# Transposing the rows of two expert stages on VectorE instead of TensorE

## What was changed

The rows are loaded by four transfers, one for each quarter of the columns, so that quarter q lies in partitions 32q to 32q+31, with row 32r+p of the tile in partition 32q+p at place r. One VectorE transpose in blocks of 32x32 then gives columns in partitions, in the new SBUF buffer `xq`; partition 32q+i holds column 128q+32c+i for chunk c, and w1 is permuted on the host to match. ScalarE's high part and VectorE's low part read `xq` instead of PSUM. The padding is copied from rows that hold it in DRAM, and its SBUF buffer is now a part of `xb`.

```diff
-        padrow = sb("padrow", [P, ROW])
+        padrow = xb[:, 1, G - 1, :]
-        xa = sb("xa", [P, D])
+        xa = sb("xa", [P, 4, P])
+        xq = sb("xq", [P, KC, P])
+        def rows_load(sp, src, landed):
+            for q in range(4):
+                sp.dma_start(xa[32 * q:32 * q + 32, :, :], src[:, q * P:(q + 1) * P].rearrange("(r p) n -> p r n", p=32)
+                             ).then_inc(landed, 16)
...
-                    sp.dma_start(rows[bass.ds(at, P), :], padrow[:, :]).then_inc(z["fill"], 16)
+                    sp.dma_start(rows[bass.ds(at, P), :], rows[PAD_ROWS:PAD_ROWS + P, :]).then_inc(z["fill"], 16)
...
-                    sp.dma_start(xa[:, :], src[:, 0:D]).then_inc(z["xa"], 16)
+                    rows_load(sp, src, z["xa"])
...
                 def xs_high(t):
                     act.wait_ge(z["x_T"], t + 1)
-                    nc.scalar.copy(xs[:, 0, :, :], ps[:, 0, :].rearrange("p (c t) -> p c t", t=P)
-                                   ).then_inc(z["xs_hi"], 1)
+                    act.wait_ge(z["mm1"], 2 * t)
+                    nc.scalar.copy(xs[:, 0, :, :], xq[:, :, :]).then_inc(z["xs_hi"], 1)
...
             def tensor_part(pe, cnt, tail=None, prev=None):
-                def x_T(t):
-                    pe.wait_ge(z["xa"], 16 * (t + 1))
-                    pe.wait_ge(z["xs_lo"], t)
-                    for c in range(KC):
-                        i = nc.tensor.transpose(ps[:, 0, c * P:(c + 1) * P], xa[:, c * P:(c + 1) * P],
-                                                ident[:, :])
-                    i.then_inc(z["x_T"], 1)
...
                     mm1(x, 0)
                     mm1(x, 1)
-                    if not late_rows:
-                        x_T(g + 1)
...
             def vector_part(dve, cnt, tail=None, prev=None):
+                def x_T(t):
+                    dve.wait_ge(z["xa"], XA * (t + 1))
+                    dve.wait_ge(z["xs_lo"], t)
+                    dve.transpose(xq[:, :, :].rearrange("p c (r t) -> p c r t", t=32),
+                                  xa[:, :, :].rearrange("p r (c i) -> p c r i", i=32)).then_inc(z["x_T"], 1)
...
                 def xs_low(t):
                     dve.wait_ge(z["xs_hi"], t + 1)
-                    dve.tensor_tensor(xs[:, 1, :, :], ps[:, 0, :].rearrange("p (c t) -> p c t", t=P),
+                    dve.tensor_tensor(xs[:, 1, :, :], xq[:, :, :],
                                       xs[:, 0, :, :].bitcast(F32), ALU.subtract).then_inc(z["xs_lo"], 1)
...
                     if not late_rows:
+                        x_T(g + 1)
                         xs_low(g + 1)
...
+    w1 = _np.concatenate([inputs["moe_w1"], inputs["moe2_w1"]])
+    host["w1"] = _np.ascontiguousarray(w1.reshape(2 * E, 4, KC, 32, F).swapaxes(1, 2).reshape(w1.shape))
```

More of the change, by code:

```diff
@@ L704, in attention_vector @@
             st.did(dve.memset(kvn[DH:P, :, :, 2 * DH + 1:2 * DH + 2], 1.0))
-            st.did(dve.memset(xb[:, :, :, D:ROW].rearrange("p b j n -> p (b j) n"), 0.0))
+            st.did(dve.memset(xb[:, 0, :, D:ROW], 0.0))
+            st.did(dve.memset(xb[:, 1, 0:G - 1, D:ROW], 0.0))
             st.wait()
@@ L771, in x_out @@
                     dve.wait_ge(scat[j], 16 * (n - 1))
+                if n == 1 and j == G - 1:
+                    dve.wait_ge(s["padding"], 16)
                 dve.wait_ge(s["xev"], g)
@@ L941, in program @@
         LAST_G = N // P + E + EARLY
+        XA = 16 * 4
         LAST_T = 2 * LAST_G
@@ L1094, in first_tile @@
                         sp.wait_ge(z["x_T"], g)
-                    sp.dma_start(xa[:, :], rows[bass.ds(at, P), 0:D]).then_inc(z["xa"], 16)
+                    rows_load(sp, rows[bass.ds(at, P), :], z["xa"])
                     if g > 0:
@@ L1148, in sync_part @@
                     sp.wait_ge(z["x_T"], g)
-                    sp.dma_start(xa[:, :], rows[0:P, 0:D]).then_inc(z["xa"], 16)
+                    rows_load(sp, rows[0:P, :], z["xa"])
                 return retired
@@ L1458, in tensor_part @@
                     last_rows, last_ranks = tail
-                    x_T(0)
                     last_rows()
@@ L1611, in vector_part @@
                     choose_last, place_last, make_table = tail
+                    x_T(0)
                     xs_low(0)
@@ L1683 @@
     host["moe2_tau"] = host["moe2_tau"].reshape(1)
-    host["w1"] = _np.concatenate([inputs["moe_w1"], inputs["moe2_w1"]])
+    w1 = _np.concatenate([inputs["moe_w1"], inputs["moe2_w1"]])
+    host["w1"] = _np.ascontiguousarray(w1.reshape(2 * E, 4, KC, 32, F).swapaxes(1, 2).reshape(w1.shape))
     host["w2"] = _np.concatenate([inputs["moe_w2"], inputs["moe2_w2"]])
```

## What the kernel has to compute

```python
x = attention(q, k, v)            # 8 x 8 x 576 x 64 -> x: 4608 x 512
# two mixture-of-experts layers in turn, E = 8, D = 512, F = 1024:
for e in range(E):
    mask = e_idx == e             # top-1 expert of each row, by argmax of logits
    h = np.maximum(x[mask] @ w1[e], 0.0)
    y[mask] = gate_w[mask, None] * (h @ w2[e])
# layer 1 (only rows with x @ w_skip > 0): x = x + y; layer 2 (all rows): x = y
```

## Baseline

| | |
|---|---|
| time, median of 3 runs | 1113.98 us (1109.69 to 1115.52) |
| profiled execution | 1109.46 us, span 1107.7 us |
| TensorE matmul busy | 1039.0 us (94%) |
| VectorE busy | 608.4 us (55%) |
| ScalarE busy | 425.7 us (38%) |
| GpSimd busy | 191.3 us (17%) |
| mean granted TensorE clock | 0.981 |
| load of `xa`, 68 times 256 KB, issue to landing | 2.8 us |
| padding write, 15 times 258 KB, issue to landing | 2.8 us |

### One profiled run, no edit

One profiled execution on the slowest core, in us unless ns is written; L12 is line 12 of the kernel. 1 busy time (PEld: TensorE's weight loads), 2 busy tenths in 40 slices (PEclk: granted clock), 3 DMA queues, 4 the chain that ended last, 5 costly groups with the idle time before them and its releaser, 6 DMA issues.

```text
span 1107.7 us, 24935 instructions
## 1 busy us (share of the span) xinstructions
PE 1039.0 (94%) x5786; PEld 892.1 (81%) x5787; DVE 608.4 (55%) x1721; ACT 425.7 (38%) x734; POOL 191.3 (17%) x292
## 2 busy tenths in 40 slices
PE   3779788998999999979999999999999999999997
PEld 3779788877888888868888877888888888888886
DVE  6797888674756658576666553622234223425422
ACT  1344354634435445355363324422233223333421
POOL 3232342530100101011101010110002100201111
PEclk9998989899999999989999999999999999999999
DMA  9787782642521613426434114742116211625440
GB/s 234 202 191 202 211 264 71 229 153 87 200 74 58 218 67 129 151 67 239 151 123 141 58 45 137 243 152 71 66 47 218 81 66 47 219 88 200 142 160 26
DMA packets 109941, 153.12 MB, mean 138 GB/s; under 512 B 53127, under 2 KB 69511, under 8 KB 109904
## 3 DMA queue, kind: packets, MB, share of 16 engines
q1 hardware_dynamic: 86304, 72.01, 22.7%
q0 software_dynamic: 22384, 80.62, 20.9%
q10 hardware_dynamic: 1216, 0.04, 0.1%
HBM read 122.59 MB, written 31.10 MB: 139 GB/s over the span
## 4 chain that ended last, share of the span: by engine, by line
PE 81%; DVE 10%; issue 5%; DMA 2%; ACT 1%; SPq 1%; DVEq 0%; POOL 0%; ACTq 0%; POOLq 0%
PE ps L1334 32%; PE ps L1354 31%; PE ps L1366 5%; PE ps L550 3%; PE ps L1327 2%; PE ps L582 2%; PE ps L1383 2%; PE ps L605 1%; PE ps L1375 1%; DVE xb L776 1%; PE ps L564 1%; DVE t L713 1%; DVE ek L737 1%; DMA kb<-in_k 1%; PE ps L592 1%
## 5 line engine op out<-in xcount | busy, mean ns | idle before, releaser
L1354 PE MATMUL ps<-wts,hs 128*128 (+1 forms) x1608 | 403.7, 400 | 3.2 <-DVE x L1499 1.7
L1334 PE MATMUL ps<-wts,xs 128*128 (+1 forms) x1608 | 379.6, 392 | 9.7 <-DVE wts L1476 7.1
L1334 PEld LDWEIGHTS ps<-wts,xs 128*128 128x128 f32 x1608 | 303.6, 189 | 74.3 <-issue 10.9
L1354 PEld LDWEIGHTS ps<-wts,hs 128*128 128x128 f32 x1608 | 293.1, 189 | 62.7 <-issue 4.0
L1282 ACT ACTIVATE hr<-ps 128x512 f32<-128x512 f32 x134 | 79.9, 597 | 233.3 <-PE ps L1334 230.0
L1481 DVE TENSOR_TENSOR xs<-ps,xs 128x512 fp32r<-128x512 f32 x68 | 47.0, 692 | 213.3 <-ACT xs L1239 213.3
L1246 ACT CAST hs<-ps 128x512 fp32r<-128x512 f32 x134 | 78.3, 586 | 206.5 <-PE ps L1354 137.8
L1487 DVE TENSOR_TENSOR hs<-ps,hs 128x512 fp32r<-128x512 f32 x134 | 92.0, 687 | 102.4 <-ACT hs L1246 96.6
L1476 DVE TENSOR_TENSOR wts<-stage,wts 128x2048 f32 x48 | 107.6, 2285 | 0.0
L291 POOL DMA_DIRECT2D stage<-in_w x52 | 39.3, 756 | 384.6 <-DVE wts L1476 363.5
L1232 ACT CAST wts<-stage 128x2048 f32 x48 | 89.1, 1909 | 0.3
(11 more groups left out here) (221 smaller groups left out, 1007.1 us busy)
## 6 DMA issues: line engine op xcount, KB each, us to landing
stage<-in_w POOLq DMA_DIRECT2D x52, 1024.0 KB, 7.3
xa<-rows SPq DMA_DIRECT2D x68, 256.0 KB, 2.8
xring<-rows SPq DMA_DIRECT2D x67, 258.0 KB, 2.9
vaug<-in_v SPq DMA_DIRECT2D x72, 128.0 KB
kb<-in_k SPq DMA_DIRECT2D x8, 1024.0 KB, 6.4
qb<-in_q SPq DMA_DIRECT2D x8, 1024.0 KB, 8.4
stage<-in_w SPq DMA_DIRECT2D x4, 1024.0 KB, 12.1
rows<-padrow SPq DMA_DIRECT2D x15, 258.0 KB, 2.8
```

Of the source, the lines that this page charges most:

```text
L1334: i = nc.tensor.matmul(ps[:, 1 + half, :], xs[:, a, c, :], wts[:, bass.ds(x & 1, 1), w, c * F + half * 512:c * F + half * 512 + 512].rearr ...
L1354: i = nc.tensor.matmul(ps[:, bank, :], hs[:, a, c, :], wts[:, bass.ds(x & 1, 1), w, KC * F + c * D:KC * F + (c + 1) * D].rearrange("p o n ...
```

## Timing with the edit

Faster: a run takes 0.77% less time than it did.

| | before | after |
|---|---|---|
| median | 1111.97 us (6 runs) | 1102.91 us (1099.58 to 1107.33, 6 runs) |
| ratio, 95% interval | | 0.9923 [0.9901, 0.9945] |
| profiled span | 1107.7 us | 1098.5 us |
| TensorE matmul busy | 1039.0 us | 1019.5 us |
| VectorE busy | 608.4 us | 652.3 us |

The account below looks back on a forecast made before the run. The prediction took TensorE to set the pace from 330 us on. Its terms, 1114 - 36 (transposes) + 3 (ReLU) + 6 (weight splits), gave 1087 us; it predicted 1086 us, range 1074 to 1110 us.

Parts of the forecast that it names:

- the price of the transposes: TensorE, from 330 us on: four transposes taken out per tile save 0.5 to 0.55 us net, 34 to 37 us in all.
- less 3 for a ReLU: Routing tiles: transposes of h, moved earlier, meet the second half's ReLU; 0.1 us lost in 29 tiles, 3 us.
- less 6 behind weight splits: Where VectorE has just split weights: transpose, copy and low part in sequence; 0.3 to 1 us per 16 experts, 6 us.
- VectorE's transpose hides in its idle time: VectorE, before the low part of x: one 128x512 transpose per tile, 0.7 us, usually hidden in idle time.
- Four smaller transfers and the DRAM padding cost nothing: Row loads and DRAM-to-DRAM padding: issued about a tile ahead, so they should cost nothing.
- The strongest way to the other side: ScalarE and VectorE wait behind splits; TensorE stalls 2.5 us in half the tiles: 85 us, 1160 us total; slower 0.11.

## Looking back

### Why the direction was right and the size was not

The main cause of the measured outcome: taking four transposes per tile out of TensorE shortens every plain tile of the second stage from 12.29 to 11.81 us, 14.1 us in 29 tiles, where TensorE was busy all the time before. The routing stage and the starts of both stages gain almost nothing and in part lose: behind weight splits on VectorE, and where a stage begins, TensorE now waits for the transpose and what follows it. With four dummy transposes per tile put back on TensorE and all else as changed, the kernel took 1123.64 us against 1102.91: TensorE's freed time is worth 20.7 us. The rest of the change costs 11.7 us (1123.64 against 1111.98, the median of 16 runs before).

The step that failed is the count: the forecast credited the price of the transposes to all 68 tiles and had no term for the tiles in which TensorE waits for others. The forecast was 36 us saved, less 3 for a ReLU, less 6 behind weight splits, 27 in all. Worked out from the tiles' lengths, the 8.6 us between the first tile and the last are 0.48 us in each of 66 tiles (32 us), less 5 us that do not arrive in 22 routing tiles, less 10 us behind splits, less 8 us in eleven tiles at the starts of the stages and around one wait for weights. Those eleven would have gained 5.3 us at that price and lost 2.7. The price was too high by 4 us, the loss in routing tiles too low by 2, that behind splits by 4, and the 8 us had no term.

- *TensorE sets the pace, and four transposes are worth 0.50 to 0.55 us net, 34 to 37 us in 68 tiles.* The price per tile was nearly right where it could be seen: 12.29 to 11.81 is 0.48 us. It failed in counting all 68 tiles. In six of the eleven tiles just named, TensorE had stood idle for 0.7 to 7.1 us in the kernel before, and time freed there bought nothing. Small idle times of TensorE elsewhere only said that nothing was late yet, not how far from late the others were. The Trainium skill, "TensorE: Matmul & The Clock Gate", Part 4: PE-mode transpose, gives about 275 ns for one transpose of 128x128 bf16 in a kernel's context; this trace had 272 ns for fp32 and is close to it. But four in a row ran overlapped in 0.60 us and were worth 0.48 us, so the duration of one is not its price.
- *The ReLU of the second half ends before the transposes of h need it, but for 0.1 us in 29 tiles, 3 us.* Half of what it cost per tile. The second ReLU starts when the first layer ends, and the transposes of x had covered it. With the second four transposes of h fed from the first half, so that they wait for no second ReLU, the plain routing tile fell from 13.47 to 13.27 us. Of 0.48 us freed, 0.24 arrived in a plain routing tile; 0.2 us went to this wait.
- *Behind weight splits, transpose, copy and low part follow one another; 0.3 to 1 us for each of 16 experts, 6 us.* The mechanism was right and named in the forecast; its size was off: a tile of 15.0 us against 13.47 is 1.5 us, for four experts of the first stage (1.8 us for a fifth, in the first six tiles), and a next tile longer by 0.15 us. The forecast charged the delay of VectorE's chain once. It missed that ScalarE, also in order, stands behind the transpose too, and that the delay comes back to TensorE twice, at the logits (0.84 us) and at the ReLUs of the next tile (0.25 us). In four tiles of the second stage, with no routing, it cost 0.2 to 0.4 us, and in the 29 others nothing. With only the order changed, each such transpose ahead of the splits, the tiles of 15.0 us took 13.47 to 13.53 us, those four 11.80 or 11.81 us, and the kernel 1096.26 us, 6.6 us less.
- *In the rest, VectorE's transpose hides in its idle time, at about 0.7 us.* Right: 0.706 us each, and doubling it left plain tiles of both stages as they were (13.45 to 13.50 and 11.80 us). The Trainium skill, "VectorE: DVE Perf Modes", The three transpose paths, says that VectorE transposes separate blocks of 32x32 only; the change agrees with it, since the loads by quarters and the reordered w1 do the rest. In the second stage, which TensorE paces, this path was the cheaper one, 11.81 us a tile against 12.29.
- *Four smaller transfers and the DRAM padding cost nothing.* Nearly right. With the rows loaded by quarters and the padding from DRAM, and nothing else changed, the kernel before took 1113.53 us, ratio 1.0028 [1.0005, 1.0052]. All plain tiles stayed the same; 1.6 us is lost in the tile where the second stage begins, at rows that can be read only when the last of the first stage are written.
- *The strongest way to the other side: stalls in half of the tiles.* It was the right mechanism in too many tiles: four or five of 67, plus those where the stages begin.

What stays open is the loss where the stages begin; no run isolated it. In the tile where the second stage begins (18.66 us before, 19.61 after) the traces show the same chain of transpose, copy and low part. Before, TensorE transposed the rows as soon as they landed and then worked on the second layer while the other two engines followed:

```profile
666.38 0.66 PE L1327 MATMUL ps<-ident,xa 128*128 128x128 f32 x4 [0.52 <-DMA xa<-rows]
666.79 3.03 PE L1354 MATMUL ps<-wts,hs 128*128 x12
670.19 5.76 PE L1334 MATMUL ps<-wts,xs 128*128 x24 [0.37 <-issue]
```

After, it had finished the second layer when the rows landed, and waited 3.02 us for the whole chain:

```profile
673.74 0.71 DVE L1481 STREAM_TRANSPOSE xq<-xa 128x512 f32<-128x512 f32 x1 [5.62 <-DMA xa<-rows]
675.22 0.69 DVE L1486 TENSOR_TENSOR xs<-xq,xs 128x512 fp32r<-128x512 f32 x1 [0.77 <-ACT xs L1252]
676.53 5.72 PE L1337 MATMUL ps<-wts,xs 128*128 x24 [3.02 <-DVE xs L1486]
```

The transfers alone made this tile 20.30 us long, so how much of the loss is theirs and how much the chain's is not settled. In the routing stage, the tile that went from 22.82 to 23.72 us had a mean clock of 0.78 against 0.85; why is open too.

### What to carry to other kernels

Work taken off the busiest engine is worth its net time only in tiles where that engine has no wait and no other in-order engine is close behind; count tiles by kind, and in each kind find how much slack the engine that gets the work has where it must start, here none behind 4.48 us of splits. When work moves to another engine, place it ahead of long work there as soon as its input is in; the same transposes, moved ahead of the splits, brought 6.6 us more. And look at what the removed work was covering: here a ReLU of 0.6 us.

### What the runs showed of the hardware

- A 128x512 fp32 transpose in blocks of 32x32 takes 0.706 us on VectorE (0.692 to 0.714), from a strided source, against 0.69 us for a subtraction of that size.
- ScalarE's copy of 128x512 took 0.615 us from SBUF and 0.581 us from PSUM; VectorE's subtraction took 0.692 us from either. Leaving PSUM bought nothing.
- TensorE's idle time can cost more than itself, but not each time. In the kernel with the doubled transpose, the granted clock had been 1.00 up to a wait of 1.64 us in which TensorE did nothing, was still 1.00 for the next 0.91 us, and then averaged 0.61 over 4.42 us, partly at the lower of the two levels; twelve matmuls took 4.58 instead of 3.0 us. Of five tiles with such a wait (1.61 to 1.68 us), three took 17.13 to 17.15 us at a mean clock of 0.90, and two 15.85 and 15.86 us at 1.00. With half of h left out, six tiles waited 1.21 to 1.23 us there: three took 16.41 to 16.47 us at 0.90, three 15.24 to 15.26 us at 1.00. In the changed kernel all five tiles with a wait of 0.79 to 0.90 us at the same place kept 1.00.
